# A fused attention, expert and channel-mixing kernel: head of the local attention reordered, weight splits cut in quarters

### Which function is being tuned?

```python
k_sum = k.reshape(B, H, nb, block, D).max(axis=3)
v_sum = v.reshape(B, H, nb, block, D).mean(axis=3)
scores = [scale * q @ k.T inside |i - j| < 16, scale * q @ k_sum.T + log(32)]   # B, H, S, D = 2, 8, 768, 64
x = softmax(scores) @ [v, v_sum]
# experts: 4, causal attention of width 64 each, the best 2 by gate
out += gate[e] * (softmax(causal(scale * x@wq[e] @ (x@wk[e]).T)) @ (x@wv[e]) @ wo[e])
# mixing: rank 32 over the sequence, then a hidden layer of 2048
u = x + (x.T @ U @ V).T
out = u + relu(u @ w_ch1) @ w_ch2
```

### Which lines change?

- In batch 0, tiles 2 and 3 write their scores to banks 4 and 5, so that four tiles have scores at once. The row maxima get a ring of 4, and the order of TensorE, VectorE and ScalarE in the head follows.
- GpSimd makes the value sums of slices 0 and 1, VectorE those of 2 and 3.
- In a cycle, VectorE takes both maxima before the two key slices.
- In batch 1 the values product of tile 0 comes ahead of the transpose of tile 3, that of tile 1 directly after the scores of tile 5; the third copy of Y comes after an exponential on ScalarE, and its low part after two normalisations on VectorE.
- GpSimd splits each weight slice in four pieces, a cast and a subtraction each.
- The last output tile is evacuated and stored in two halves, by semaphores of their own.
- A pad of 24 words goes into SBUF ahead of the large regions.

```diff
+M_RING = 4
+PIECES = 4
-        neg_row_max = sb("neg_row_max", [P, 2, PAIRS], F32)
+        neg_row_max = sb("neg_row_max", [P, M_RING, PAIRS], F32)
+        sb("pad", [P, 24], F32)
+        def score_bank(b, t):
+            return 4 + t % 2 if b == 0 and t in (2, 3) else t % 2
...
-            first_value_sums()
+            first_value_sums(0)
+            first_value_sums(1)
...
-                step(nc.gpsimd.tensor_copy(hi, stage[:, i % 2, 0:width]))
-                step(nc.gpsimd.tensor_tensor(lo, stage[:, i % 2, 0:width], hi, ALU.subtract))
+                for a in range(0, width, width // PIECES):
+                    piece = slice(a, a + width // PIECES)
+                    step(nc.gpsimd.tensor_copy(hi[:, piece], stage[:, i % 2, piece]))
+                    step(nc.gpsimd.tensor_tensor(lo[:, piece], stage[:, i % 2, piece], hi[:, piece], ALU.subtract))
...
# ScalarE, b == 0
                     local_exp(b, 0)
                     local_exp(b, 1)
+                    local_exp(b, 2)
                     local_evacuate(b, 0)
-                    local_exp(b, 2)
+                    local_exp(b, 3)
                     local_evacuate(b, 1)
-                    local_exp(b, 3)
+                    summary_rows(b)
+                    local_exp(b, 4)
                     local_evacuate(b, 2)
-                    local_exp(b, 4)
+                    local_exp(b, 5)
                     local_evacuate(b, 3)
-                    summary_rows(b)
-                    local_exp(b, 5)
# ScalarE, b == 1
+                    local_exp(b, 5)
                     y_high(b - 1, 2)
-                    local_exp(b, 5)
...
-            for c in range(KC):
+            for c in range(KC - 1):
                 evacuate(NTT - 1, c)
+            act.wait_ge(acc_done, NTT * KC)
+            nc.scalar.activation(out_last[:, 0:HALF], bank(acc_bank(NTT - 1, KC - 1), 0, HALF), copy
+                                 ).then_inc(last_left, 1)
+            nc.scalar.activation(out_last[:, HALF:TT], bank(acc_bank(NTT - 1, KC - 1), HALF, TT), copy
+                                 ).then_inc(last_right, 1)
# VectorE, b == 0
-                    for t in range(4):
-                        local_max(b, t)
-                        key_window(b, t + 2)
-                        if t + 1 < PAIRS:
-                            value_sums(b, t + 1)
-                    for t in (4, 5):
-                        local_max(b, t)
-                        key_window(b, t + 2)
+                    local_max(b, 0)
+                    key_window(b, 2)
+                    local_max(b, 1)
+                    key_window(b, 3)
+                    local_max(b, 2)
+                    local_max(b, 3)
+                    key_window(b, 4)
+                    value_sums(b, 2)
+                    key_window(b, 5)
+                    value_sums(b, 3)
+                    local_max(b, 4)
+                    key_window(b, 6)
+                    local_max(b, 5)
+                    key_window(b, 7)
...
-                    y_low(b - 1, 2)
...
+                    if b > 0 and j == 3:
+                        y_low(b - 1, 2)
...
-                        for t in (2 * j, 2 * j + 1):
-                            local_max(b, t)
-                            if t + 2 < NT:
-                                key_window(b, t + 2)
+                        local_max(b, 2 * j)
+                        local_max(b, 2 * j + 1)
+                        for t in (2 * j + 2, 2 * j + 3):
+                            if t < NT:
+                                key_window(b, t)
# TensorE, b == 0
                     local_scores(b, 0)
                     local_scores(b, 1)
+                    local_scores(b, 2)
+                    local_scores(b, 3)
                     pe.wait_ge(ident_made, 1)
                     local_transpose(b, 0)
-                    local_scores(b, 2)
-                local_transpose(b, 1)
-                local_scores(b, 3)
-                local_transpose(b, 2)
-                local_scores(b, 4)
-                local_transpose(b, 3)
-                local_scores(b, 5)
-                if b == 0:
+                    local_transpose(b, 1)
+                    local_scores(b, 4)
+                    local_transpose(b, 2)
                     sum_rows(b)
-                local_values(b, 0)
-                local_values(b, 1)
+                    local_scores(b, 5)
+                    local_transpose(b, 3)
+                    local_values(b, 0)
+                    local_values(b, 1)
+                else:
+                    local_transpose(b, 1)
+                    local_scores(b, 3)
+                    local_transpose(b, 2)
+                    local_scores(b, 4)
+                    local_values(b, 0)
+                    local_transpose(b, 3)
+                    local_scores(b, 5)
+                    local_values(b, 1)
                 for j in range(3, CYCLES + 1):
                     local_transpose(b, 2 * j - 2)
+                    if j == 3:
+                        local_scores(b, 2 * j)
                     local_transpose(b, 2 * j - 1)
                     if j < CYCLES:
-                        local_scores(b, 2 * j)
+                        if j > 3:
+                            local_scores(b, 2 * j)
                         local_scores(b, 2 * j + 1)
```

More of the change, by code:

```diff
@@ L257, in out_block @@
         def out_block(n):
-            return out_last[:] if n == NTT * KC - 1 else out_sb[:, n % 3, :]
+            return out_sb[:, n % 3, :]
         def names(text):
@@ L299, in build @@
             "w2_hi_made w2_first w2_ready hidden_done h_hi_made h_ready ff_done")
-        acc_done, copied = names("acc_done copied")
+        acc_done, copied, last_left, last_right, last_stored = names(
+            "acc_done copied last_left last_right last_stored")
         block = ctx.enter_context(nc.Block())
@@ L388, in _ @@
                 w2_load(m)
-            for n in range(NTT * KC):
+            for n in range(NTT * KC - 1):
                 tile, c = n // KC, n % KC
@@ L392, in _ @@
                 sp.dma_start(out_t[c, :, TT * tile:TT * tile + TT], out_block(n)).then_inc(stored[n % 3], 16)
+            for part, made in ((0, last_left), (1, last_right)):
+                a = HALF * part
+                sp.wait_ge(made, 1)
+                sp.dma_start(out_t[KC - 1, :, TOK - TT + a:TOK - TT + a + HALF], out_last[:, a:a + HALF]
+                             ).then_inc(last_stored, 16)
             for s in range(3):
-                sp.wait_ge(stored[s], 16 * (NTT * KC // 3))
+                sp.wait_ge(stored[s], 16 * ((NTT * KC - 1 - s + 2) // 3))
+            sp.wait_ge(last_stored, 32)
             sp.wait_ge(table_loaded, 1)
@@ L435, in _, with first_value_sums @@
             tree = y_all[:].rearrange("p i e d -> p (i e d)")[:, 0:S // 2].rearrange("p (n k) -> p n k", n=NBLK)
-            def first_value_sums():
-                rows = vT[:, 0, :].rearrange("p (n k) -> p n k", k=BLOCK)
+            def first_value_sums(p):
+                rows = vT[:, p, :].rearrange("p (n k) -> p n k", k=BLOCK)
                 pool.wait_ge(sums_zeroed, 1)
-                pool.wait_ge(vcols_loaded[0], 16)
+                pool.wait_ge(vcols_loaded[p], 16)
                 step(nc.gpsimd.tensor_tensor(tree, rows[:, :, 0:BLOCK // 2], rows[:, :, BLOCK // 2:BLOCK], ALU.add))
@@ L446, in first_value_sums @@
                     k //= 2
-                step(nc.gpsimd.tensor_tensor(v_sums[:, 0, 0, WK:KEYS].unsqueeze(2), tree[:, :, 0:1], tree[:, :, 1:2],
+                step(nc.gpsimd.tensor_tensor(v_sums[:, 0, p, WK:KEYS].unsqueeze(2), tree[:, :, 0:1], tree[:, :, 1:2],
                                              ALU.add))
                 pool.sem_inc(sums_made, 1)
-            first_value_sums()
+            first_value_sums(0)
+            first_value_sums(1)
             pool.wait_ge(vcols_loaded[PAIRS - 1], 16)
@@ L529, in local_exp @@
                     last = nc.scalar.activation(probs_l[:, t % P_RING, KEYS * p:KEYS * p + KEYS],
-                                                bank(t % 2, KEYS * p, KEYS * p + KEYS), ACT.Exp,
-                                                bias=neg_row_max[:, t % 2, p:p + 1])
+                                                bank(score_bank(b, t), KEYS * p, KEYS * p + KEYS), ACT.Exp,
+                                                bias=neg_row_max[:, t % M_RING, p:p + 1])
                 last.then_inc(probs_ready, 1)
@@ L612, in evacuate @@
                 act.wait_ge(acc_done, n + 1)
-                if 3 <= n < NTT * KC - 1:
+                if n >= 3:
                     act.wait_ge(stored[n % 3], 16 * (n // 3))
@@ L747, in local_max @@
                 dve.wait_ge(scores_done, b * NT + (t + 1))
-                nc.vector.tensor_reduce(neg_row_max[:, t % 2, :],
-                                        bank(t % 2, 0, PAIRS * KEYS).rearrange("p (c k) -> p c k", c=PAIRS),
```

(42 more changed lines are left out.)

### What does the profiler show before the change?

The page is one execution under the profiler, slowest core; times in us unless marked ns, Lnnn a source line. Parts: engine busy times, 40 slices in busy tenths (PEclk is TensorE's granted clock), DMA queues, the critical chain, the costliest instruction groups (busy, mean ns, idle before and its releaser), DMA issues.

```text
span 444.2 us, 8152 instructions
## 1 busy us (share of the span) xinstructions
PE 435.1 (98%) x3356; PEld 373.2 (84%) x3356; DVE 189.4 (43%) x416; ACT 163.2 (37%) x357; POOL 71.3 (16%) x78
## 2 busy tenths in 40 slices
PE   8899999999999999999999999999999999999997
PEld 6789988889899988889888888888888888888885
DVE  6676468884676476533444442210111111111110
ACT  2676147774773258752222222221111113111112
POOL 3378500000101407102333330000000000000000
PEclk9999999999999999999999999999999999999999
DMA  8975128603336153000324210001000002000002
GB/s 237 260 167 175 50 72 238 171 4 80 81 101 212 52 134 135 2 1 1 116 98 142 72 49 0 2 34 61 1 0 1 0 0 97 0 0 1 0 1 94
DMA packets 25349, 32.70 MB, mean 74 GB/s; under 512 B 14720, under 2 KB 14736, under 8 KB 25312
## 3 DMA queue, kind: packets, MB, share of 16 engines
q1 hardware_dynamic: 24656, 29.57, 23.1%
q0 software_dynamic: 656, 2.60, 1.8%
HBM read 25.87 MB, written 3.15 MB: 65 GB/s over the span
## 4 chain that ended last, share of the span: by engine, by line
PE 87%; ACT 4%; DVE 3%; DMA 2%; SPq 2%; issue 1%; DVEq 0%; ACTq 0%
PE ps L1061 21%; PE ps L1063 21%; PE ps L1062 21%; PE ps L1134 5%; PE ps L1115 4%; PE ps L1014 3%; PE ps L1043 2%; PE ps L1100 2%; PE ps L1027 2%; SPq L321 2%; PE ps L1102 2%; ACT probs L569 2%; DMA vT<-in_v_cols 1%; PE ps L1142 1%; ACT probs L529 1%; DVE neg_max L833 1%
## 5 line engine op out<-in xcount | busy, mean ns | idle before, releaser
L881 DVE SCALAR_TENSOR_TENSOR h_lo<-ps,h_hi 128x512 fp32r<-128x512 f32 x48 | 33.1, 691 | 139.4 <-ACT h_hi L608 139.1
L608 ACT ACTIVATE h_hi<-ps 128x512 fp32r<-128x512 f32 x48 | 28.8, 600 | 141.7 <-PE ps L1063 141.7
L1062 PE MATMUL ps<-h_lo,w2b_hi 128*128 128x512 f32 x156 | 61.0, 391 | 0.0
L1063 PE MATMUL ps<-h_hi,w2b_lo 128*128 128x512 f32 x156 | 60.9, 391 | 0.0
L1061 PE MATMUL ps<-h_hi,w2b_hi 128*128 128x512 f32 x156 | 60.8, 390 | 0.0
L1063 PE MATMUL ps<-y_hi,wf_lo 128*128 128x512 f32 x96 | 37.9, 395 | 0.0
L1061 PE MATMUL ps<-y_hi,wf_hi 128*128 128x512 f32 x96 | 37.8, 393 | 0.0
L1062 PE MATMUL ps<-y_lo,wf_hi 128*128 128x512 f32 x96 | 37.7, 393 | 0.0
L1061 PEld LDWEIGHTS ps<-h_hi,w2b_hi 128*128 128x128 f32 x156 | 29.3, 188 | 6.7
L1062 PEld LDWEIGHTS ps<-h_lo,w2b_hi 128*128 128x128 f32 x156 | 29.3, 188 | 6.5
L833 DVE TENSOR_REDUCE neg_max<-ps 128x1 f32<-128x768 f32 (+5 forms) x48 | 27.7, 619 | 16.4 <-ACT probs L569 8.4
(11 more groups left out here) (144 smaller groups left out, 862.7 us busy)
## 6 DMA issues: line engine op xcount, KB each, us to landing
v_win<-in_v_rows SPq DMA_DIRECT2D x24, 195.0 KB, 3.1
stage<-in_w_up SPq DMA_DIRECT2D x8, 512.0 KB, 3.9
w_stage<-in_w_down SPq DMA_DIRECT2D x16, 256.0 KB, 4.5
kT<-in_k_cols SPq DMA_DIRECT2D x8, 400.0 KB, 6.2
q_bd<-in_q_tiles SPq DMA_DIRECT2D x48, 64.0 KB, 3.9
vT<-in_v_cols SPq DMA_DIRECT2D x8, 384.0 KB, 6.4
q_b<-q_a SPq DMA_DIRECT2D x16, 192.0 KB, 3.3
out_t<-out_sb SPq DMA_DIRECT2D x11, 256.0 KB, 2.1
```

The source lines that it names most:

```text
L608: nc.scalar.activation(h_hi[:, n % 2, :], bank(4 + n % 2), ACT.Relu).then_inc(h_hi_made, 1)
L881: nc.vector.scalar_tensor_tensor(h_lo[:, n % 2, :], bank(4 + n % 2), 0.0, h_hi[:, n % 2, :], ALU.max, ALU.subtract).then_inc(h_ready, 1)
L1062: mm(out, w_hi, x_lo, start=False, stop=False, skip_group_check=True)
L1063: return mm(out, w_lo, x_hi, start=False, stop=stop, skip_group_check=True)
```

### What were the times without the change?

| | |
|---|---|
| median of 3 runs | 446.42 us (445.81 to 446.92) |
| the profiled execution | 445.96 us, span 444.2 us |
| TensorE busy | 435.1 us, 98% of the span |
| VectorE, ScalarE, GpSimd busy | 189.4, 163.2, 71.3 us |
| TensorE busy in 0 to 10, 10 to 20, 20 to 30, 30 to 40 us | 8.94, 7.80, 9.09, 9.89 us |
| TensorE busy in 110 to 120 us | 9.07 us |
| granted clock of TensorE | 1.0 throughout |

### What was expected?

The prediction took TensorE to set the time: 446.4 us before, +2.4 for its wait at batch 0's value projection, -0.7 for batch 1, 0 for last output and pad, sum 448.1; it predicted 448.0 us, range 446.1 to 449.4.

### Did it help?

About level: a run takes 0.46% more time than it did.

The changed kernel takes 448.42 us (448.14 to 448.93, 5 runs), the kernel before 446.16 us beside it: a ratio of 1.0046, with an interval of 1.0032 to 1.0061. The profiled execution took 448.14 us, its span is 446.3 us. Every ratio here is over the fast runs of both kernels; it can differ by about 0.001 from the quotient of the two medians, which lies inside the interval each time.

The account below looks back on a forecast made before the run.

Parts of the forecast that it names:

- The cost of the quarters: GpSimd's split of four input weight slices: six more operations per slice at 0.25 us, 1.5 us each, 6 us in all.
- The start of the split: GpSimd in the head: copy of the summary rows at about 20.9 us, not 23.19, so the split starts 2.3 us earlier.
- The slack before: Value projection of batch 0, kernel before: split signal at about 39.6 us, TensorE began at 39.91, slack only 0.3 us.
- The wait as a cost: Value projection of batch 0: TensorE stands still until the split is ready, +1.6 to +3.4 us, say +2.4.
- The pad as nothing: SBUF pad ahead of the large regions: moves addresses alone, 0 us.
- Batch 1: TensorE's waits for exponentials in batch 1 shrink by the new order and later Y copies, -0.7 us.
- The halved last output: End of the kernel: two short copies and two stores instead of one, about 0 us.

### Why was the prediction right, and which of its steps were wrong?

The main cause of the slowdown: GpSimd's split of the four input weight slices in quarters takes 19.8 us in place of 14.3, and TensorE stands before the first value projection for 4.8 us. With the splits made whole again and all else of the change kept, the kernel took 443.54 us (0.9947 of the kernel before); with the quarters alone in the kernel before it took 452.56 us (1.0131). The changed kernel stands at 448.42 us, the kernel before at 446.16 us. The whole cost of the quarters is larger than the difference of 2.3 us: the faster hidden layer and the new order in batch 1, 3.3 us together, pay for most of it.

- **The cost of the quarters: right for a slice, too large in sum.** The forecast took a fixed part per GpSimd operation from two sizes, and from it 1.5 us more per slice. Measured: 4.30 in place of 2.76 us from the first cast to the end of a slice's last subtraction (+1.54). A subtraction's slope over its size is, by the medians, (1.84 - 1.29) us / 260 elements = 2.1 ns; it is the part beside this slope, paid 32 times instead of 8, that grew. Over four slices the forecast had 6.0 us and the split grew by 5.5 (19.8 against 14.3 us), because in the profile before the third slice took 0.7 us longer than the others: it waited 0.38 us for its load, and its two operations were slower. By the Trainium skill, GPSIMD Engine Reference, section 3.1 Elementwise — side-by-side cycle accounting, an elementwise operation on two inputs takes about 2.6 cycles an element; at the 1.2 GHz of that page this is an estimate of 2.2 ns, and the trace agrees with its 2.1.
- **The start of the split: wrong.** It was said to follow the copy of the summary rows, 2.3 us sooner. The copy did begin sooner by 2.8 us (20.43 in place of 23.19 us), but the split then waited 1.54 us for the first slice's load and began only 1.3 us sooner, at 23.27 us. That load is the next limit: in two other executions of kernels with this order the split could begin only at 26.5 us for the same reason.
- **The slack before: misread.** The signal was put at 39.6 us, where GpSimd's next operation begins. In the changed kernel TensorE starts 0.34 us after the last subtraction is done (43.07 to 43.41 us), while GpSimd still issues a load; in three more kernels with quartered splits it is 0.33 to 0.34 us. By this estimate the signal of before came at about 38.81 + 0.34 = 39.15 us, and the slack was 0.8 us and not 0.3. From there it is -1.3 for the start and +5.5 for the split: 43.4 us. The forecast's 43.3 us for the end of the split came out of three errors that cancel: +0.45 us for the signal, +0.5 for the quarters, -1.0 for the start.
- **The wait as a cost: too small.** The value projection was said to come 2.4 us later; it came 3.5 us later (43.41 against 39.91 us). The forecast's own end of the split at 43.3 us gives 3.4, but it was averaged with an end at 41.5 us that no row bore out.
- **The clock: missed.** The forecast priced the wait as idle time alone. The granted clock fell to 0.50 during it (1.2 in place of 2.4 GHz) and stayed there until the slice from 47 to 48 us, and the stretch from the first value projection to the first query projection took 13.03 us in place of 11.17: 1.86 us more. With 40 matmuls on zeros in the wait, the clock stayed at 1.0 and the stretch took 11.17 us. The Trainium skill, TensorE: Matmul & The Clock Gate, Part 1, has a TensorE that was idle run at 1.2 GHz and a busy one at 2.4; the traces agree, with 0.50 and 1.00 as the granted clock.
- **The pad as nothing: wrong.** It was said to move addresses alone, at a cost of 0. But addresses do matter here. The pad of 24 words and the 8 more words of the maxima's ring move the three large regions (projections, experts, local attention) by 128 bytes, and a step of 18 matmuls in the hidden layer falls from 4.13 to 4.08 us, 2.34 us in all. Without the pad (a shift of 32 bytes) the step is 4.17 us, and with a pad of 128 bytes alone in the kernel before it is 4.08 us and the kernel took 444.9 us, 0.9964 of the time before.
- **Batch 1: right.** Its head was to save 0.7 us and saved 0.94: TensorE's waits for exponentials there, 0.9 us before, are gone. The stretch from the first query projection to the first value projection of batch 1 took 82.5 to 82.6 us in all four kernels with the new order, at either place of the regions, and 83.5 to 84.0 in three with the old one.
- **The halved last output: put at 0.** From the last activation of the hidden layer to the end it took 0.14 us more (8.80 against 8.66 us). No run took this part of the change alone.

So the mechanism of the slowdown was foreseen, but that the time came so close (448.0 predicted, 448.42 measured) is luck: two missing terms, +1.9 for the clock and -2.3 for the pad, nearly cancel. The wait was forecast 1.1 us too small besides. In the changed kernel: +3.50 wait, +1.86 clock, -0.94 batch 1, -0.04 between, -2.34 addresses, +0.14 tail = +2.18 us.

What stays open: which tensor's address makes the matmuls slower and by what mechanism. The products of Y with the folded weights lose the most: they began 232 ns apart in the kernel before and 235 ns with the regions 32 bytes further, the products of the hidden values 228 and 230 ns, and all of them 227 ns with the regions 128 bytes further.

Open too is how much of the new order in batch 0's head remains once the splits are whole. The last two transposes before the value projection began at 37.5 to 40.2 us in four traces of the new order and at 39.1 to 40.4 us in three of the old one. In the changed kernel they began 1.5 us sooner than before, but with the splits made whole they began 0.65 us later (39.71 against 39.06 us), so this gain is not shown to be there in every execution.

### What carries over to other kernels?

Work cut in pieces on an engine with a fixed cost per operation is paid for by whoever waits for the last piece: look at the slack of that signal first (it was 0.8 us), and cut only where a reader starts on the first piece; here TensorE waited for one signal after the last. Price a wait of several microseconds on TensorE with the slow clock that follows it, and read what the next limit is, here a load, when a wait is moved forward. When a change shifts tensors in SBUF, compare the pitch of the longest matmul stream in both traces before anything else is explained.

### What did the runs show of the hardware?

- The rate of this dense stream of 512-column matmuls depended on where the large regions lie in SBUF. Steps of 18 such matmuls took 4.127 us with the regions as before, 4.173 us with them 32 bytes further, and 4.080 us with them 128 bytes further: 229, 232 and 227 ns a matmul. From the first to the last activation of the hidden layer it was 222.5 and 222.6 us in the two kernels with the regions as before, 224.5 us in the one with 32 bytes, and 220.2 us in all four with 128 bytes.
- A single wait of TensorE inside a busy kernel halved its granted clock in three kernels (0.50, that is 1.2 in place of 2.4 GHz), and the low level outlasts the wait: the stretch behind it took 1.4 us more after a wait of 3.5 us, 1.9 after 4.8 and 2.8 after 5.9.
- GpSimd could begin on the first weight slice, when its load had landed, between 23.3 and 26.5 us in four executions with the same order of loads. With quartered splits the value projection followed it: at 43.4 us after a landing at 23.3, at 46.6 and 46.8 us after landings at 26.5.
